# Turning attention probabilities on VectorE in 32x32 squares instead of on TensorE

### Which function is being tuned?

```python
scores = scale * np.matmul(q_c, k_c.transpose(0, 1, 2, 4, 3))
scores = scores - np.max(scores, axis=-1, keepdims=True)
attn = np.exp(scores)
attn = attn / (np.sum(attn, axis=-1, keepdims=True) + 1e-09)
x = np.matmul(attn, v_c)                      # regrouped to 4608 x 512
h = x @ w_in
y = np.where(h > 0.0, h, np.exp(np.minimum(h, 0.0)) - 1.0) @ w_out
z = (1.0 / (1.0 + np.exp(-(y @ w_gate))) * (y @ w_val)) @ w_out2
```

### What does the change do?

From the second tile on, the turn is no longer done by TensorE and ScalarE. VectorE turns the 128x128 blocks of the probabilities in sixteen instructions a batch, each taking one 32x32 square of all eight blocks (32 partitions x 256 elements), four instructions in each of the slots 2, 4, 6 and 8 behind the normalising, and writes probs_T directly. The products with the values stand nine slots behind the normalising (seven before), ahead of them TensorE waits for the shift of the scores, and the second batch begins two slots later. The first tile keeps the TensorE turn, with the functions cut down to that use.

```diff
--- before.py
+++ after.py
@@ -60,10 +60,12 @@
+    TURNS = ((0, 4), (4, 8), (8, 12), (12, 16))
     BATCHES = GROUPS // 2
-    ATTENTION_AT = [{offset: 0, offset + 12: 1} for offset in (2, 4, 8, 11)]
-
-    FIRST_ATTENTION_AT = [{8: 0, 17: 1}, {10: 0, 18: 1}, {13: 0, 22: 1}, {15: 0, 25: 1}]
+    ATTENTION_AT = [{2: 0, 16: 1}, {4: 0, 18: 1}, {6: 0, 20: 1}, {13: 0, 27: 1}]
+    FIRST_ATTENTION_AT = [{6: 0, 16: 1}, {7: 0, 18: 1}, {8: 0, 20: 1}, {15: 0, 27: 1}]
     ctx = ExitStack()
     with ctx:
@@ -429,10 +431,10 @@
                 span = expd[:, first:first + pairs, :, :]
                 nc.scalar.activation(span, span, ACT.Exp, scale=SCALE).then_inc(exp_done, pairs // PAIRS)
-            def copy_probs_T(done, dst, src, pairs=2 * PAIRS):
-                act.wait_ge(probs_turned, done)
-                nc.scalar.activation(dst[:, 0:pairs, :, :].rearrange("p (b x) e s -> p b (x e s)", b=2), src,
-                                     ACT.Copy).then_inc(pT_ready, pairs // PAIRS)
+            def copy_probs_T(g):
+                act.wait_ge(probs_turned, g + 1)
+                nc.scalar.activation(probs_T[0][:, 0:PAIRS, :, :].rearrange("p (b x) e s -> p b (x e s)", b=2),
+                                     left(FIRST_DUO[g]), ACT.Copy).then_inc(pT_ready, 1)
             def stage_x(tile, b):
                 act.wait_ge(attn_done, batch_done(tile, b))
@@ -445,9 +447,7 @@
                     nc.scalar.activation(x_hi[:, kt, :], stage[:, kt, :], ACT.Copy).then_inc(x_hi_ready, 1)
             def attention(tile, t, at):
-                S_AT, _, P_AT, O_AT = at
-                if t in P_AT:
-                    copy_probs_T(batch_done(tile, P_AT[t]), probs_T[P_AT[t]], duo_banks[ATTN_DUO][:, :, :])
+                S_AT, _, _, O_AT = at
                 if t in O_AT:
                     if O_AT[t] == 0 and (not isinstance(tile, int) or tile > 1):
                         act.wait_ge(y_stored, 16 * (tile - 1))
@@ -564,10 +564,10 @@
             for g in range(GROUPS):
                 exp_scores(g + 1, g % 2 * PAIRS, PAIRS)
                 if g >= 1:
-                    copy_probs_T(g, probs_T[0], left(FIRST_DUO[g - 1]), PAIRS)
+                    copy_probs_T(g - 1)
                     round_w1(g - 1)
                     round_first_x(g - 1)
-            copy_probs_T(GROUPS, probs_T[0], left(FIRST_DUO[GROUPS - 1]), PAIRS)
+            copy_probs_T(GROUPS - 1)
             round_first_x(GROUPS - 1)
             for n in range(GROUPS - 1, SPLIT_EARLY):
                 round_w1(n)
@@ -593,7 +593,10 @@
                 nc.vector.reduce_max(rowmax[:, 0:pairs, :], scores, AX.X).then_inc(max_done, groups)
                 dve.wait_ge(max_done, done)
-                wait(dve, probs_turned, done - 2)
+                if pairs == PAIRS:
+                    wait(dve, probs_turned, done - 2)
+                else:
+                    dve.wait_ge(pT_ready, done - 2)
                 nc.vector.tensor_tensor(expd[:, first:first + pairs, :, :], scores,
                                         rowmax[:, 0:pairs, :].unsqueeze(3).to_broadcast([P, pairs, 2, CHUNK]),
                                         ALU.subtract).then_inc(shifted, groups)
@@ -623,8 +626,23 @@
                     nc.vector.tensor_tensor(x_lo[:, kt, :], stage[:, kt, :], x_hi[:, kt, :].bitcast(F32),
                                             ALU.subtract).then_inc(x_lo_ready, 1)
+            def turn_probs(tile, b, begin, end):
+                dve.wait_ge(probs_ready, batch_done(tile, b))
+                probs = expd[:, :, :, :].rearrange("p a c s -> p a (c s)")
+                turned = probs_T[b][:, :, :, :].rearrange("p a e s -> p a (e s)")
+                for n in range(begin, end):
+                    queries, keys = slice(n // 4 * 32, n // 4 * 32 + 32), slice(n % 4 * 32, n % 4 * 32 + 32)
+                    made = nc.vector.transpose(turned[keys, :, queries], probs[queries, :, keys])
+                if end == 16:
+                    made.then_inc(pT_ready, 2)
             def attention(tile, t, at):
-                S_AT, NORM_AT = at[0:2]
+                S_AT, NORM_AT, TURN_AT, _ = at
+                for k, (begin, end) in enumerate(TURNS):
+                    if t - 2 * k in TURN_AT:
+                        turn_probs(tile, TURN_AT[t - 2 * k], begin, end)
                 if t in S_AT:
                     shift_scores(batch_done(tile, S_AT[t]), duo_banks[ATTN_DUO][:, :, :])
                 if t in NORM_AT:
@@ -782,13 +800,13 @@
                                                     qk_in[rows, g, 0, 2 * a + e, :], qk_in[rows, g, 1, 2 * a + e, :], start=True, stop=True)
                 last.then_inc(scores_done, 1)
-            def turn_probs(done, dst, first=0, pairs=2 * PAIRS):
-                pe.wait_ge(probs_ready, done)
-                for a in range(pairs):
-                    cols = a % (pairs // 2) * P
-                    last = nc.tensor.transpose(dst[:, a // (pairs // 2), cols:cols + P],
-                                               expd[:, first + a, :, :].rearrange("p c s -> p (c s)"), identity[:, :])
-                last.then_inc(probs_turned, pairs // PAIRS)
+            def turn_probs(g):
+                pe.wait_ge(probs_ready, g + 1)
+                for a in range(PAIRS):
+                    cols = a % (PAIRS // 2) * P
+                    last = nc.tensor.transpose(left(FIRST_DUO[g])[:, a // (PAIRS // 2), cols:cols + P],
+                                               expd[:, g % 2 * PAIRS + a, :, :].rearrange("p c s -> p (c s)"), identity[:, :])
+                last.then_inc(probs_turned, 1)
             def attend(g, dst, turned):
                 for a in range(PAIRS):
@@ -822,8 +840,6 @@
                         pe.wait_ge(g_ready, 4)
                     for h in range(2):
                         score(2 * S_AT[t] + h, (left, right)[h](ATTN_DUO))
-                if t in P_AT:
-                    turn_probs(batch_done(tile, P_AT[t]), duo_banks[ATTN_DUO][:, :, :])
             def three(dst, pairs, start, stop):
@@ -891,6 +907,9 @@
                             pe.wait_ge(qk_loaded[2 * at[0][t] + h], 16 * (tile + 2))
                         wait(pe, x_staged, GROUPS * tile + 2 * at[0][t])
+                    if t in at[3] and not last:
+                        pe.wait_ge(shifted, batch_done(tile + 1, at[3][t]))
                     if kind == "up":
                         h_block(tile, f, first)
                     elif not before:
@@ -976,7 +995,7 @@
                 if g + 1 == GROUPS:
                     pe.wait_ge(x_lo_ready, 2)
-                turn_probs(g + 1, left(FIRST_DUO[g]), g % 2 * PAIRS, PAIRS)
+                turn_probs(g)
                 if g == 0:
                     keep_busy(6, bank[5])
                 elif g == 1:
```

### What does the profiler show before the change?

The page is one execution under the profiler, slowest core; times in us unless marked ns, Lnnn a source line. Parts: engine busy times, 40 slices in busy tenths (PEclk is TensorE's granted clock), DMA queues, the critical chain, the costliest instruction groups (busy, mean ns, idle before and its releaser), DMA issues.

```text
span 1687.8 us, 26005 instructions
## 1 busy us (share of the span) xinstructions
PE 1679.8 (100%) x10302; PEld 1476.8 (87%) x10302; DVE 812.7 (48%) x1269; ACT 505.3 (30%) x870; POOL 310.7 (18%) x263
## 2 busy tenths in 40 slices
PE   8999999999999999999999999999999999999999
PEld 7888888888888888888899999999999999999998
DVE  4655455656556454545345444334435334444433
ACT  4442332323332323322331232232233233123222
POOL 4443322222213120001201031031031003003000
PEclk9999999999999999999999999999999999999999
DMA  8124333332323240001285445445446444544541
GB/s 338 57 94 156 116 134 115 103 124 87 130 84 133 84 140 25 25 0 63 88 310 207 175 181 216 158 153 228 174 175 225 160 166 175 206 174 174 189 153 38
DMA packets 42098, 241.88 MB, mean 143 GB/s; under 512 B 4032, under 2 KB 4032, under 8 KB 30656
## 3 DMA queue, kind: packets, MB, share of 16 engines
q1 hardware_dynamic: 42048, 241.19, 39.2%
HBM read 193.99 MB, written 47.19 MB: 143 GB/s over the span
## 4 chain that ended last, share of the span: by engine, by line
PE 99%; DMA 1%; SPq 0%; DVE 0%; ACT 0%; POOL 0%; issue 0%
PE banks L831 64%; PE banks L925 31%; PE banks L798 1%; PE banks L781 1%; PE banks L789 1%; PE banks L853 1%; DMA raw<-in_w 1%; SPq L228 0%; SPq L225 0%; POOL expd L361 0%; DVE z_rows L770 0%; DVE x_lo L748 0%; ACT weights L421 0%; DVE rowsum L604 0%; ACT x_hi L558 0%
## 5 line engine op out<-in xcount | busy, mean ns | idle before, releaser
L925 PE MATMUL banks<-x_op,ring 128*128 128x384 f32 x3024 | 533.0, 335 | 0.0
L925 PEld LDWEIGHTS banks<-x_op,ring 128*128 128x128 f32 x3024 | 526.2, 188 | 4.8 <-issue 0.5
L831 PE MATMUL banks<-act_hi,weights 128*128 128x512 f32 x1152 | 356.9, 391 | 0.0
L831 PE MATMUL banks<-x_hi,weights 128*128 128x512 f32 x1128 | 350.6, 392 | 0.0
L831 PE MATMUL banks<-wo,a_ring 128*128 128x512 f32 x1296 | 300.9, 390 | 0.0
L831 PEld LDWEIGHTS banks<-wo,a_ring 128*128 128x128 f32 x1296 | 242.7, 188 | 49.2
L831 PEld LDWEIGHTS banks<-act_hi,weights 128*128 128x128 f32 x1152 | 214.8, 188 | 45.0
L831 PEld LDWEIGHTS banks<-x_hi,weights 128*128 128x128 f32 x1128 | 209.4, 188 | 43.1
L662 DVE TENSOR_TENSOR u<-first_product,banks 128x384 f32<-128x384 f32 x144 | 79.7, 554 | 311.2 <-PE banks L925 311.1
L831 PE MATMUL banks<-act_lo,weights 128*128 128x512 f32 x576 | 224.4, 390 | 0.0
L831 PE MATMUL banks<-x_lo,weights 128*128 128x512 f32 x564 | 219.7, 390 | 0.0
(11 more groups left out here) (67 smaller groups left out, 990.7 us busy)
## 6 DMA issues: line engine op xcount, KB each, us to landing
ring<-gv_scratch SPq DMA_DIRECT2D x72, 1792.0 KB, 7.3
gv_scratch<-prep_parts SPq DMA_DIRECT2D x24, 896.0 KB, 4.5
qk_in<-in_qk SPq DMA_DIRECT2D x36, 512.0 KB, 5.4
v_rows<-in_v SPq DMA_DIRECT2D x36, 256.0 KB, 4.3
y_scratch<-stage SPq DMA_DIRECT2D x9, 1024.0 KB, 4.9
y_in<-y_scratch SPq DMA_DIRECT2D x6, 1536.0 KB, 11.1
raw<-in_w SPq DMA_DIRECT2D x16, 512.0 KB, 10.4
out<-z_rows SPq DMA_DIRECT2D x5, 1536.0 KB, 11.4
```

The costliest lines, as they stand in the source:

```text
L831: last = nc.tensor.matmul(dst, stationary, moving, start=start and j == 0, stop=stop and j == 2)
L925: last = nc.tensor.matmul(dst, w_parts[:, a, :], x_parts[:, b, :], start=BEGINS[j] and k == 0 and i == 0, stop=k == KH - 1 and i == 2, ski ...
```

### How long did it take before?

| | |
|---|---|
| median of 3 runs | 1690.15 us (1689.8 to 1690.21) |
| the profiled execution: its own time, its span | 1689.63 us, 1687.8 us |
| PE busy | 1679.8 us (100%), 10302 matmuls |
| DVE busy | 812.7 us (48%) |
| ACT busy | 505.3 us (30%) |
| POOL busy | 310.7 us (18%) |
| chain that ended last | PE 99%, of it L789 (the TensorE turn) 1% |
| granted TensorE clock | 0.999 |

### What was expected?

TensorE was taken as the bound: waits of 2.1 us or somewhat more against 0.79 us saved lose about 1.3 to 1.8 us in each of 14 batches, some 20 us, giving 1710 us, range 1688 to 1734.

### Did it help?

Run time went up by 4.3%.

The kernel became slower: 1762.78 us (median; 1761.95 to 1764.86) against 1689.97 us, ratio 1.0434, 95% interval 1.0421 to 1.0447.

What follows compares the result with a forecast made beforehand.

Steps and rivals of the forecast that it cites:

- The prediction's sum: Whole kernel: about 1.3 to 1.8 us lost in each of 14 batches, some 20 us in all.
- The bound and the saving: TensorE bounds the kernel; eight transposes a batch fewer save 0.79 us, at most 12.6 us over 16 batches.
- The mechanism of the wait: VectorE takes up slot 5's block 4.7 us late behind the normalising; TensorE reaches the values first and waits.
- 2.1 us or somewhat more: TensorE's wait at the values: VectorE ends 23.9 us after slot 5, TensorE arrives at 21.8 us.
- four passes and four quarters: VectorE's queue behind slot 5: 4.7 us lag, 13.7 of passes and 5.5 of turning end at 23.9 us.
- the step of a turning instruction: On VectorE, estimated from element counts: 256 elements step by about 0.34 us, 1.4 us for a slot's four.
- The first tile: Loss at the values counted in 14 batches only, while the transposes' saving was counted in 16.
- the strongest way to the other side: Turning instruction steps by 0.2 us or less, nothing waits: about 1678 us; faster by over 0.2% had 0.16.

### Why the prediction got the direction and missed the size

The main cause of the 73 us (1689.97 to 1762.78): the last four of the sixteen turning instructions stand in VectorE's in-order queue behind four whole passes of the ELU chain (min to remainder of one hidden slice), so the product with the values, on TensorE, waits 53.8 us over 16 batches, and TensorE's granted clock falls to half behind most of these waits. With one instruction in place of sixteen (it leaves the squares in their places) and all else as changed, the kernel took 1679.17 us; with the sixteen packed into three slots, one pass earlier, 1694.66 us.

The trace closes as a sum: 53.8 us of waits at the values, 4.1 us of shorter waits in the first tile, and some 30 us of slow matmuls, less the 12.6 us of the transposes that went, are 75 us. The prediction's sum had about 33 us of waits (2.1 to 2.6 us in 14 batches), nothing for slow matmuls, and the same 12.6 us.

- **The bound and the saving were right.** The prediction had TensorE as the bound and 0.79 us a batch saved. With the one instruction a tile of two batches went from 94.1 to 92.3 us, 0.9 us a batch.
- **The mechanism of the wait was right.** The prediction said that VectorE, though half idle over the span, is 4.7 us behind after the normalising, does not catch up, and so delivers after TensorE has reached the values. In the trace of the kernel after, the lag in the same place was 4.7 us (the block of slot 5 ended at 354.97, VectorE took it up at 359.67), and the wait came behind it, at the values.
- **The clock was left out, the largest miss.** The sum priced a wait at its own length and put slow matmuls behind it at nothing, without a reason. Behind a wait of 4.53 us the granted clock was 0.50, the values took 1.99 us where they had taken 1.16, and the next matmuls were slow. The Trainium skill, "TensorE: Matmul & The Clock Gate", section "Part 1: The HAM clock gate", says that activity releases the throttle and an idle TensorE falls back to half rate; the trace agrees, with 0.50 after the wait and 1.00 before it. Against the kernel with the one instruction, which has the same number of matmuls and hardly a wait, TensorE's busy time is 30.9 us longer (1696.9 against 1666.0). With the wait filled by transposes the clock stayed and the kernel took 1746.6 us, so keeping it gave back 16 us net: the slow matmuls had also given VectorE time, and the filling was too long in some batches.
- **The wait was mis-sized: "2.1 us or somewhat more"; it was 3.4 us on average.** The prediction had four passes and four quarters (of four turning instructions each) end 23.9 us behind the block of slot 5; in the traced batch they ended 26.3 us behind it. Of these 2.4 us, 1.6 are the step of a turning instruction, estimated at 0.34 us. Its length was estimated well (0.42 us by the same working; 0.436 measured), but the 0.08 us by which elementwise instructions begin ahead of their neighbour's end were taken off it, and the turning instructions do not overlap: four took 1.78 us, 0.445 each. The other 0.8 us are the passes, 14.5 us where the sum had 13.7: the first remainder took 1.04 us instead of 0.69, and the overlap at the edges of the quarters went too. A pass and a quarter are thus 5.35 us where two blocks take 5.44, so hardly any lag is made up. The Trainium skill, "VectorE: DVE Perf Modes", section "Two Vector instructions with no wait between them", says that an instruction whose input or output starts in another group of 32 partitions than the one before starts only when all earlier ones have finished; each of the sixteen writes another such group than its neighbour, and the trace's 0.445 beside 0.436 agrees with it. So do the edges of the quarters: the first of the sixteen, which starts in the same group as the instruction ahead, begins 0.07 us before that one's end (363.47 against 363.54), and the first of the second quarter, which reads another group, 0.03 us behind it.
- **The first tile was put at next to nothing.** The sum counted 14 of the 16 batches. The first tile lost 16.4 us: waits of 5.56 and 2.37 us at its two value products, 4.1 us in three shorter waits, and slow matmuls behind them. Its first batch also has a tighter schedule than the others: the values stand eight slots behind the normalising there, not nine. With one instruction in place of sixteen this tile ended only 1.9 us later than before (121.62 against 119.76 us), so 14.5 of the 16.4 us come with the other fifteen instructions; two of the three shorter waits stay in that run and belong to the schedule.

The prediction also named the strongest way to the other side: a turning instruction of 0.2 us or less, no wait, and 1678 us. No turning instruction was that short. But the run with one instruction of 1.24 us in place of sixteen shows that where the turn is done in time the saving is what was forecast: 1679 us.

### What carries over to other kernels?

Work moved to an engine that is half idle on average is as late as that engine's queue is at that place: count the whole passes that stand ahead of the last piece, and put that piece a pass earlier before changing anything else. Price a new wait on TensorE twice, by its length and by the slow matmuls behind it: here 53.8 us of waits brought some 30 us of slow matmuls. A turn cut into squares of 32 partitions pays by the instruction: sixteen took 7.1 us where one over all 128 partitions, which leaves the squares in their places, took 1.24.

### What did the runs show of the hardware that was not expected?

- One turning instruction of 128 partitions x 1024 elements took 1.24 us, one of 32 x 256 took 0.436: that is no less than the 0.42 us which the elementwise rows over all 128 partitions give, as an estimate, for 256 elements, and neighbours that write other partitions do not overlap.
- A wait does not always cost the clock. In two late batches the values waited 1.33 us and ran at 1.16 us, and the matmuls behind them at full speed; behind 2.77 us they still took 1.16, and the matmuls right behind them were slow:

```profile
736.92 1.16 PE L816 MATMUL banks<-probs_T,v_rows 64*64 64x64 f32 x64 [1.33 <-issue]
738.01 0.73 PE L847 MATMUL banks<-act_hi,weights 128*128 128x512 f32 x2
...
791.36 1.16 PE L816 MATMUL banks<-probs_T,v_rows 64*64 64x64 f32 x64 [2.77 <-issue]
792.45 1.04 PE L847 MATMUL banks<-act_hi,weights 128*128 128x512 f32 x2
793.28 0.63 PE L847 MATMUL banks<-act_lo,weights 128*128 128x512 f32 x1
```

- A slower TensorE hides part of VectorE's lag: with the clock kept up by filling, the stretch ahead of the values of a tile's second batch grew from 3.45 to 4.27 us. The first min behind the normalising stood 17.95 us ahead of TensorE's end of work there, and 17.11 with the filling; from it to the last quarter's end it took 21.3 us in both.
- In the window from 720 to 810 us, where GpSimd does nothing, the two waits at the values were 1.33 and 2.77 us, against 3.0 to 4.6 us in the eleven batches from 172 to 693 us, where it works. The passes and quarters took as long (21.3 us against 21.3 to 21.7); what is smaller is VectorE's lag behind the normalising. VectorE's remainder instruction points to GpSimd: of its 144, the 97 with no GpSimd instruction beside them took at most 0.69 us, and of the 47 others 28 took 0.79 to 2.18. But the DMA traffic differs too (23 against 102 GB/s), and no run took GpSimd's work out by itself, so the reason is not shown.
